# Feed-forward waits on rectified tiles split by half, and three output halves moved to the end of the attention, in a one-core attention and feed-forward kernel

### What is the reference?

```python
scores = np.matmul(q, k.transpose(0, 1, 3, 2)) / np.sqrt(64)      # q, k, v: 4 x 12 x 448 x 64
scores = cap * np.tanh(scores / cap)
scores = scores - np.max(scores, axis=-1, keepdims=True)
attn = np.exp(scores)
attn = attn / (np.sum(attn, axis=-1, keepdims=True) + 1e-09)
x = np.matmul(attn, v).transpose(0, 2, 1, 3).reshape(1792, 768)
h = x @ w_in                                                      # 768 x 2048
g = np.where(h > 0.0, h, np.exp(np.minimum(h, 0.0)) - 1.0)
return g @ w_out                                                  # 2048 x 768
```

### What does the change do?

A hidden tile's product waits, for its accumulator, until the sum of the tile two before is made (`g_sum_ready`) and not until that tile's low part is made (`g_ready`). The output products of the first half wait for the first 8 tiles, those of the second half for all 16; the first two output blocks wait for the sums of the last two tiles, whose accumulators they take. In the table, output half (4, 1) goes from the end of step 10 to the last gap of step 11, ahead of the flush (the last head's probability products), (5, 0) from ahead of the flush to behind it, and turn 4 from the middle of step 11 to between (5, 0) and (5, 1).

```diff
-    + [[[("y", c, 0)], [("yt", c - 1)] if c else [], [("y", c, 1)]] for c in range(CO - 1)]
-    + [[[], [("yt", CO - 2)], [("y", CO - 1, 0), ("flush",), ("y", CO - 1, 1), ("yt", CO - 1)]]]
+    + [[[("y", c, 0)], [("yt", c - 1)] if c else [], [("y", c, 1)]] for c in range(CO - 2)]
+    + [[[("y", CO - 2, 0)], [("yt", CO - 3)], []]]
+    + [[[], [], [("y", CO - 2, 1), ("flush",), ("y", CO - 1, 0), ("yt", CO - 2), ("y", CO - 1, 1), ("yt", CO - 1)]]]
...
                 if t >= 2:
-                    pe.wait_ge(g_ready, m * KF + t - 1)
+                    pe.wait_ge(g_sum_ready, m * KF + t - 1)
...
                 if c == 0:
-                    pe.wait_ge(g_ready, m * KF + (KF if h else KF - 1))
-                if h == 0 and c >= 2:
+                    pe.wait_ge(g_ready, m * KF + (h + 1) * HALF)
+                if h == 0 and c < 2:
+                    pe.wait_ge(g_sum_ready, m * KF + KF - 1 + c)
+                elif h == 0:
                     pe.wait_ge(y_copied, m * CO + c - 1)
```

### Where does the old version spend its time?

The page is one execution under the profiler, slowest core; times in us unless marked ns, Lnnn a source line. Parts: engine busy times, 40 slices in busy tenths (PEclk is TensorE's granted clock), DMA queues, the critical chain, the costliest instruction groups (busy, mean ns, idle before and its releaser), DMA issues.

```text
span 768.5 us, 9511 instructions
## 1 busy us (share of the span) xinstructions
PE 727.9 (95%) x3546; PEld 640.9 (83%) x3546; DVE 519.6 (68%) x716; ACT 355.4 (46%) x478; POOL 267.7 (35%) x163
## 2 busy tenths in 40 slices
PE   6989897987999989999999998999999999999997
PEld 5545587876899978999999997999999998999996
DVE  3779887979867687888956476879875466554000
ACT  5979564646465526445635434554744541110000
POOL 2213175554676642333433341424343250000000
PEclk8999999989999999999999999999999999999999
DMA  5332456666487676556645437656654526667542
GB/s 121 91 93 49 96 202 203 204 210 223 121 265 248 256 236 209 159 171 221 190 144 183 153 104 197 191 181 195 201 173 156 168 85 211 224 213 274 206 178 72
DMA packets 118237, 135.88 MB, mean 177 GB/s; under 512 B 69328, under 2 KB 94352, under 8 KB 112048
## 3 DMA queue, kind: packets, MB, share of 16 engines
q1 hardware_dynamic: 117232, 131.16, 52.9%
q0 software_dynamic: 960, 4.13, 1.9%
HBM read 104.60 MB, written 30.67 MB: 176 GB/s over the span
## 4 chain that ended last, share of the span: by engine, by line
PE 83%; DVE 8%; DMA 5%; SPq 2%; issue 1%; ACT 1%; POOL 1%; DVEq 0%
PE acc_ps L365 19%; PE acc_ps L366 19%; PE acc_ps L367 19%; PE s_ps L324 5%; PE s_ps L325 4%; PE o_ps L338 4%; DMA qk_nat<-in_k 4%; PE o_ps L353 3%; PE o_ps L354 3%; PE o_ps L355 3%; DVE g_hi L653 3%; PE qk_ps L313 2%; PE yt_ps L403 1%; DVE g_lo L655 1%; SPq L223 1%
## 5 line engine op out<-in xcount | busy, mean ns | idle before, releaser
L754 POOL TENSOR_TENSOR prob_lo<-prob,prob_hi 112x896 fp32r<-112x896 f32 x72 | 158.7, 2204 | 132.8 <-DVE prob_hi L590 132.8
L365 PE MATMUL acc_ps<-x_hi,w_hl 128*128 128x448 f32 x384 | 144.8, 377 | 14.9 <-DVE g_lo L655 12.3
L366 PE MATMUL acc_ps<-x_lo,w_hl 128*128 128x448 f32 x384 | 143.3, 373 | 0.0
L367 PE MATMUL acc_ps<-x_hi,w_hl 128*128 128x448 f32 x384 | 143.1, 373 | 0.0
L365 PE MATMUL acc_ps<-g_hi,w_hl 128*128 128x448 f32 x384 | 141.3, 368 | 0.0
L366 PE MATMUL acc_ps<-g_lo,w_hl 128*128 128x448 f32 x384 | 140.7, 366 | 0.0
L367 PE MATMUL acc_ps<-g_hi,w_hl 128*128 128x448 f32 x384 | 140.6, 366 | 0.0
L479 ACT ACTIVATE prob<-s_ps,tanh_scale 112x896 f32<-112x896 f32 x84 | 84.7, 1009 | 67.1 <-PE s_ps L325 65.8
L508 ACT ACTIVATE e_sb<-acc_ps 128x448 f32<-128x448 f32 x64 | 34.8, 544 | 151.7 <-PE acc_ps L367 151.7
L365 PEld LDWEIGHTS acc_ps<-x_hi,w_hl 128*128 128x128 f32 x384 | 74.4, 194 | 23.9 <-POOL w_hl L760 10.1
L482 ACT ACTIVATE prob<-prob,cap_sb 112x896 f32<-112x896 f32 x84 | 87.8, 1045 | 2.7
(11 more groups left out here) (56 smaller groups left out, 1056.6 us busy)
## 6 DMA issues: line engine op xcount, KB each, us to landing
w_hl<-w_split SPq DMA_DIRECT2D x48, 768.0 KB, 4.8
w_hl<-w_split SPq DMA_DIRECT2D x36, 1024.0 KB, 4.9
w_split<-w_hl SPq DMA_DIRECT2D x16, 768.0 KB, 5.5
w_split<-w_hl SPq DMA_DIRECT2D x12, 1024.0 KB, 6.6
w_raw<-in_moe_w_in SPq DMA_DIRECT2D x16, 384.0 KB, 3.8
w_raw<-in_moe_w_out SPq DMA_DIRECT2D x12, 512.0 KB, 4.4
qk_nat<-in_q SPq DMA_DIRECT2D x48, 112.0 KB, 4.9
qk_nat<-in_k SPq DMA_DIRECT2D x48, 112.0 KB, 4.9
```

Of the source, the lines that this page charges most:

```text
L365: nc.tensor.matmul(acc[:, 0:S], wh, rows_hi(a), start=first and a == 0, stop=False)
L366: nc.tensor.matmul(acc[:, 0:S], wh, rows_lo(a), start=False, stop=False)
L367: last = nc.tensor.matmul(acc[:, 0:S], wl, rows_hi(a), start=False, stop=final and a == blocks - 1)
L754: nc.gpsimd.tensor_tensor(prob_lo[u][:, :, :], prob[u][:, :, :], prob_hi[u][:, :, :].bitcast(F32), ALU.subtract).then_inc(prob_lo_ready, 1)
```

### How long did it take before?

| what | value |
|---|---|
| median of 3 runs | 767.24 us (766.69 to 769.8) |
| the profiled execution, time / span | 770.32 us / 768.5 us |
| TensorE matmul busy | 727.9 us (95%) |
| VectorE, ScalarE, GpSimd busy | 519.6, 355.4, 267.7 us |
| mean granted TensorE clock | 0.977 |
| 120 to 180 us (pass 1): TensorE, VectorE, GpSimd busy | 52.34, 50.21, 32.78 us, clock 0.92 |
| 300 to 360 us (pass 2): TensorE, VectorE, GpSimd busy | 60.00, 52.03, 23.99 us, clock 1.00 |
| 490 to 550 us (pass 3): TensorE, VectorE, GpSimd busy | 60.00, 50.07, 20.58 us, clock 1.00 |

### What did the forecast say?

The prediction took TensorE to bound the kernel, busy 727.9 of 768.5 us. Its terms summed as 767.2 - 11 + 4 + 1.5 - 0.6 = 761 us, range 754 to 769.

### What happened to the run time?

Slower: a run takes 0.57% more time than it did.

The kernel after took 771.61 us (median of 7 runs, 770.58 to 776.25) against 767.24 us (7 runs, 765.38 to 769.8). The ratio is 1.0057 with an interval of 1.0029 to 1.0084: slower by some 4.4 us, outside the predicted range. What changed place in the table is two output halves, (4, 1) and (5, 0), and turn 4; half (5, 1) stayed behind the flush.

What follows compares the result with a forecast made beforehand.

Steps and rivals of the forecast that it cites:

- the empty stretch: Middle of step 11, passes 1 to 3: score and probability products wait, some 0.5 us each pass, 1.5 us lost.
- the gain of pass 1: Hidden stages of pass 1: waiting for the sum removes six low-part waits; ceiling 17 us, 11 us taken as gain.
- VectorE's idle 9.8 of 60 us: Pass 1: all that can be squeezed before VectorE is the limit, some 13 us over the 80 us of these steps.
- two such slow stretches: Pass 1, after waits: about 15 matmuls start 0.37 us apart, not 0.20; 2.6 us more, two counted, 5 us.
- the time between the passes: Ends of passes 1 and 2: about 2 us less cover for the next heads' load, twice, 4 us lost.
- The last pass: Last pass: one 0.6 us wait for a copied block is saved.
- The prediction's own strongest case for a slower kernel: Pass 1 gives only 4 us, longer next-head waits cost 5 us each: 773 us; chance of slower 0.17.

### Why was the prediction wrong?

**The cause of the loss.** Half (4, 1) of the output, 24 matmuls, left the end of step 10, where it covered the way of the probabilities through ScalarE, VectorE and GpSimd. In two kernels with the new waits and with turn 4 behind the flush, which differ in the place of this half alone, the time was 760.71 us with it at the end of step 10 and 774.86 us with it at the end of step 11: 14.2 us, more than all else that the change brought. TensorE then waits for the probabilities' low part 3.8, 1.4 and 1.4 us at the ends of passes 1, 2 and 3; with the half in its old place it waits for it nowhere.

**The first step that failed: the empty stretch was sized far too small, and laid at the wrong gap.** The prediction gave some 0.5 us in each of three passes, 1.5 us in all, for the empty middle of step 11, and showed no working for it. The stages measured +7.30, +2.58 and +2.54 us, 12.4 us in all. The wait does stand in step 11, but the chain of the probabilities begins with the second score product of step 10, and what had covered it was half (4, 1): the kernel of 760.71 us has the middle of step 11 empty too, and no such wait. In passes 2 and 3 the wait was 1.4 us, and the rest went in smaller gaps around it. In pass 1 a cast of VectorE took 4.49 us and not 0.39, while GpSimd worked without a break from 257.75 to 262.54, and `prob_hi`, then `prob_lo`, came behind it: a wait of 3.78 us. After it 11 matmuls started 0.37 us apart and not 0.20, another 1.9 us, and the rest of the 7.30 us went in smaller gaps. The profile gives a granted clock of 0.50 for these matmuls:

```profile
267.30:271.40 4.10, 4.10 (x12) 3.64 (x11) 3.52 (x5) 2.11 (x3) 3.54 (x3) 0.50 0.31 126
```

That is the lower of the clock's two levels, 1.2 GHz, after the engine had stood still for those 3.78 us. The trace of the kernel before showed the same 4.49 us cast, and so does that of the kernel of 760.71 us (260.78 to 265.28): it costs only where nothing covers it.

**The second step that failed: the gain of pass 1 was put at 11 us and came to 1.8.** The step is that VectorE's idle 9.8 of 60 us could be squeezed out until it was the limit. They were used up, but by longer instructions. These are the busy times of the engines from head 1 to head 8 of pass 1, before and after (stretch, then busy time with the number of instructions of TensorE, its weight loads, VectorE, ScalarE and GpSimd; clock, share of the DMA engines, GB/s):

```profile
91.50:209.80 118.30, 102.47 (x475) 91.16 (x476) 102.31 (x120) 64.53 (x87) 68.98 (x37) 0.93 0.57 188
```

```profile
88.70:205.20 116.50, 101.83 (x475) 90.98 (x476) 108.94 (x120) 63.84 (x87) 71.01 (x37) 0.92 0.59 191
```

The same 120 instructions of VectorE took 108.94 us and not 102.31: 6.6 us more. The new waits do this: in the same stretch VectorE was busy 101.00 us with the new table and the old waits, 100.03 us with the old waits and head 7's load issued early, and 109.73 us with the new waits and the old table. The groups that grew (busy us and mean ns of one, the stretch above, first before, then after):

```profile
L653 DVE CAST g_hi<-e_sb 128x448 fp32r<-128x448 f32 x16 | 26.1, 1629 | 0.6
L655 DVE TENSOR_TENSOR g_lo<-e_sb,g_hi 128x448 fp32r<-128x448 f32 x16 | 16.0, 1000 | 0.5
L648 DVE TENSOR_SCALAR e_sb<-e_sb 128x448 f32<-128x448 f32 x16 | 13.4, 836 | 9.8 <-ACT e_sb L508 9.8
```

```profile
L656 DVE CAST g_hi<-e_sb 128x448 fp32r<-128x448 f32 x16 | 26.9, 1683 | 0.6
L658 DVE TENSOR_TENSOR g_lo<-e_sb,g_hi 128x448 fp32r<-128x448 f32 x16 | 18.2, 1135 | 0.5
L651 DVE TENSOR_SCALAR e_sb<-e_sb 128x448 f32<-128x448 f32 x16 | 17.3, 1084 | 2.8 <-ACT e_sb L511 2.7
```

The minimum (`TENSOR_SCALAR`) took 3.9 us more and its idle time before it fell from 9.8 to 2.8 us: VectorE began it sooner and was held longer. The instruction that reads the accumulator (`L650`, `L653`) kept its 0.62 us. The Trainium skill, "SBUF — State Buffer", in "Who interferes with whom", says that a VectorE copy, cast or tensor-scalar in a two-port mode, or one with two inputs in SBUF, contends with GpSimd for a pair of ports that one of the two holds for its whole instruction. The trace agrees: in this stretch of the kernel after, the casts took up to 4.07 us and the minimum up to 4.14 us where 0.39 us is the undisturbed time, the subtraction up to 2.70 us where it is 0.63 us, while the one with an input in PSUM took 0.62 us all 16 times. That GpSimd does the holding is read from these times and from the ends of the casts; no kernel without GpSimd's work beside VectorE was run. So TensorE's wait moved from the low part of one tile to the sum of the next (7.1 us in four waits), and after one of them, of 3.42 us, some 15 matmuls started 0.37 us apart again, 2.8 us more. Of the 5 us that the prediction counted for two such slow stretches (the trace of the kernel before has 3.1 and 1.6 us), more than half thus stayed. At step 6 TensorE stood 7.6 us for the load of head 7, where 3.56 us was the wait before. That load was not the limit either: issued early, with the new waits, it was there, and TensorE stood 5.37 us for VectorE's split of head 6; the kernel took 765.25 us, and 766.96 us with the early load alone. With the new waits alone, the old table kept, the time was 766.82 us against 768.08 us of the kernel before beside it, ratio 1.0 (0.997 to 1.003).

**The third step that failed: the time between the passes was forecast 4 us longer and came out 6.7 us shorter.** The prediction counted the cover in matmuls: the next batch's first heads are loaded once half (5, 0) is done, and with the flush ahead of it some 2 us of cover go. The cover did shrink, from 7.96 to 5.97 us at the end of pass 2 (from the issue of the first load to the start of TensorE's wait). But the loads came faster. What the prediction left out is the store of the output's first 640 columns (1120 KB), which waits for turn 4. Before, GpSimd issued it at 455.64 us, 1.1 us ahead of the first of the loads; now at 461.85 us, 1.5 us behind the first of them and 0.8 us behind the second, which are q and k of head 0:

```profile
455.64 0.68 POOL L806 DMA_DIRECT2D out<-y_rows  x1
```

```profile
456.74 1.40 SPq L223 DMA_DIRECT2D qk_nat<-in_q  x1
458.19 2.13 SPq L223 DMA_DIRECT2D qk_nat<-in_k  x1
```

```profile
460.38 0.60 SPq L224 DMA_DIRECT2D qk_nat<-in_q  x1
461.03 0.62 SPq L224 DMA_DIRECT2D qk_nat<-in_k  x1
```

```profile
461.85 0.67 POOL L809 DMA_DIRECT2D out<-y_rows  x1 [9.21 <-DVE y_rows L666]
```

(The first two fences are the kernel before, the last two the kernel after.) On the chain of waits the load of k took 8.99 us before, 6.04 us after, and 7.35 us with the new table and the old waits, where the order of store and loads is that of the kernel after and TensorE still waited 2.08 us. So the order goes with a faster load, but does not set its time alone:

```profile
458.19 8.99 DMA qk_nat<-in_k
```

```profile
461.03 6.04 DMA qk_nat<-in_k
```

```profile
466.59 7.35 DMA qk_nat<-in_k
```

(Before, after, and the new table with the old waits.) The waits of 2.05 and 2.52 us fell to none and 0.77 us, and the matmuls at the slow pace behind them went with them. Moving turn 4 behind the flush is the only difference between the kernel with the new waits alone (766.82 us, ratio 1.0) and one of 760.71 us (ratio 0.9911), in which neither wait is left: 6.1 us by the medians, 0.9% by the ratios, each against its own runs of the kernel before (768.08 and 766.87 us). It has three waits of 1.5 us for copied rows in their place, which are counted in this. There 8.8 us lie between the first load and the store (276.42 and 285.21 us). Not all of it is the store: the cover between the first load and the transposes grew too, from 7.97 to 9.07 us at the end of pass 2, and the wait of 0.6 us for a copied block in the last pass went as well. With the cover of 9.07 us alone, loads that take the 10.5 us of the kernel with the new waits alone would have left a wait of 1.4 us. That the store slows the loads is thus argued from the times of issue; a store put later with turn 4 left in its place wasn't tried.

**The last pass** was forecast 0.6 us shorter, for one wait for a copied block; it came out 0.84 us shorter. The sum by stages is -1.8 + 12.4 - 6.7 - 0.8 = 3.1 us, the medians differ by 4.4 us. The prediction's own strongest case for a slower kernel, that VectorE and GpSimd would keep their pace in pass 1 and the waits for the next heads grow, had half of the reason: only a small part of the gain of pass 1 came, but those waits became shorter, and the loss lay where the prediction had put 1.5 us.

### What carries over to other kernels?

Before work is taken from between a product and the product that needs what becomes of it, add up the chain between the two from the slowest instances in the trace, not from the medians: here 0.39 and 4.49 us were the same instruction. An idle sixth of an engine is no reserve where another engine holds it up; here TensorE was released earlier and the same 120 instructions of VectorE took 6.6 us more. And where a transfer is on the path, look at what else is issued within a few us of it: here a changed order of a 1120 KB store and four loads of 112 KB went with loads that came sooner by more than the 2 us of matmuls taken from before them.

### What was not expected of the hardware?

A VectorE cast that finds GpSimd at work can be held through more than one of its instructions: the cast at 258.30 us waited out one of 2.45 us and the one of 2.38 us behind it, and ended 0.25 us after the second. The same shows at 147.45 us (4.01 us). The longest such cast, in the kernel before, took 5.68 us, through the rest of one instruction of GpSimd and two more, and again ended 0.25 us after the last (177.43 against 177.18 us):

```profile
171.75 5.68 DVE L653 CAST g_hi<-e_sb 128x448 fp32r<-128x448 f32 x1
```

```profile
170.83 2.21 POOL L754 TENSOR_TENSOR prob_lo<-prob,prob_hi 112x896 fp32r<-112x896 f32 x1 [0.66 <-DVE prob_hi L590]
173.00 4.18 POOL L760 TENSOR_TENSOR w_hl<-w_raw,w_hl 128x768 fp32r<-128x768 f32 x2
```
